# A linear-attention kernel with two MLPs: another order of VectorE's work beside the matmuls, and two weight loads split in four

### What does this kernel compute?

```python
def _attn_ref(r, k, v, w, u):                      # B=4, H=8, S=768, D=48
    state = np.zeros((B, H, D, D), dtype=np.float32)
    for t in range(S):
        kt, vt, rt, wt = (k[:, :, t], v[:, :, t], r[:, :, t], w[:, :, t])
        cur = np.einsum('bhd,bhe->bhde', u[None] * kt, vt)
        y[:, :, t] = np.einsum('bhd,bhde->bhe', rt, state + cur)
        state = wt[:, :, :, None] * state + np.einsum('bhd,bhe->bhde', kt, vt)
    return y

def _moe_ref(x, w_in, w_out):                      # 3072 x 384, inner 2048
    h = x @ w_in
    g = h * np.clip(h + 3.0, 0.0, 6.0) / 6.0
    return g @ w_out

def _moe2_ref(x, w1, w2, w3, w_out):               # inner 1024
    return ((x @ w1) * (x @ w2) @ w3) @ w_out
```

### Which lines change?

In the slots, DVE makes the gate of slot n+1 right behind g_lo of slot n, then the attention work of slot n, and only then the piece of weights. In the head, `scale(0, 3)` goes ahead of the `diag` mask and of `merge(0, 0)`, and `scale(0, 4)` ahead of `merge(0, 1)`. w_out2 and the first half of w3T are loaded in two parts each, part 0 of both first; the halves of `form_w34` come earlier on PE (seven of sixteen ahead of `attention(1, 0)`), and the copies of its results on ACT are placed to suit.

```diff
+            def load_quarter(i):
+                rows = slice(i * NF2 // 2, (i + 1) * NF2 // 2)
+                sp.dma_start(w_out2_sb[:, rows, :], w_out2[:, rows, :]).then_inc(w_out2_loaded[i], 16)
+                sp.dma_start(w3T_sb[0][:, rows, :], w3T[:, rows, 0:FF2 // 2]
                              ).then_inc(w3T_loaded[i], 16)
...
-            sp.dma_start(w_out2_sb[:], w_out2).then_inc(w_out2_loaded, 16)
-            load_w3T(0)
+            load_quarter(0)
+            load_quarter(1)
...
+            scale(0, 3)
+            merge(0, 0)
             nc.vector.tensor_copy(
                 diag[:], bmask[:].unsqueeze(1).unsqueeze(3).to_broadcast([P, PAIRS, C // E4, E4])
             ).then_inc(masks_made, 1)
-            merge(0, 0)
-            scale(0, 3)
+            scale(0, 4)
             merge(0, 1)
-            scale(0, 4)
             head_products_by_token(0)
...
+            gate(0)
             for n in range(SLOTS):
-                gate(n)
                 rest_of_gated(n)
+                if n + 1 < SLOTS:
+                    gate(n + 1)
+                if step_at(n):
+                    after(*step_at(n))
                 if W_HEAD + n < NW:
                     split_weight(W_HEAD + n)
-                if step_at(n):
-                    after(*step_at(n))
                 for g in split_at(n):
                     split_x(g)
...
             def form_w34(f, half):
-                if half == 0:
-                    pe.wait_ge(w3T_loaded[f // 4], 16)
-                    if f == 0:
-                        pe.wait_ge(w_out2_loaded, 16)
-                    if f >= 2:
-                        pe.wait_ge(w34_copied, f - 1)
+                if f == 0:
+                    pe.wait_ge(w_out2_loaded[half], 16)
+                    pe.wait_ge(w3T_loaded[half], 16)
+                elif f == 4:
+                    pe.wait_ge(w3T_loaded[2], 16)
+                if half == 0 and f >= 2:
+                    pe.wait_ge(w34_copied, f - 1)
...
             attention(0, 1)
+            form_w34(0, 0)
             attention(0, 2)
-            form_w34(0, 0)
+            form_w34(0, 1)
             attention(0, 3)
-            form_w34(0, 1)
+            form_w34(1, 0)
+            form_w34(1, 1)
             attention(0, 4)
-            form_w34(1, 0)
+            form_w34(2, 0)
             attention(0, TURN)
-            form_w34(1, 1)
+            form_w34(2, 1)
             attention(0, READ_A)
-            form_w34(2, 0)
+            form_w34(3, 0)
             attention(0, READ_B)
             attention(1, 0)
-            form_w34(2, 1)
-            form_w34(3, 0)
-            attention(1, 1)
             form_w34(3, 1)
             form_w34(4, 0)
-            attention(1, 2)
+            attention(1, 1)
             form_w34(4, 1)
             form_w34(5, 0)
+            attention(1, 2)
+            form_w34(5, 1)
+            form_w34(6, 0)
             attention(1, 3)
-            form_w34(5, 1)
-            for f in (6, 7):
-                form_w34(f, 0)
-                form_w34(f, 1)
+            form_w34(6, 1)
+            form_w34(7, 0)
+            form_w34(7, 1)
             pe.wait_ge(w34_copied, NF2 - 1)
             hidden(0)
             pe.wait_ge(w34_copied, NF2)
             hidden(1)
```

More of the change, by code:

```diff
@@ L242, in gated_linear_attention_two_mlps @@
         x2_stored = sem("x2_stored")
-        w_out2_loaded = sem("w_out2_loaded")
-        w3T_loaded = [sem(f"w3T_loaded{i}") for i in range(2)]
+        w_out2_loaded = [sem(f"w_out2_loaded{i}") for i in range(2)]
+        w3T_loaded = [sem(f"w3T_loaded{i}") for i in range(3)]
         w34_part = sem("w34_part")
@@ L424, in load_rk_over @@
                     load_r(p)
-            def load_w3T(i):
-                sp.dma_start(w3T_sb[i][:], w3T[:, :, i * FF2 // 2:(i + 1) * FF2 // 2]
+            def load_quarter(i):
+                rows = slice(i * NF2 // 2, (i + 1) * NF2 // 2)
+                sp.dma_start(w_out2_sb[:, rows, :], w_out2[:, rows, :]).then_inc(w_out2_loaded[i], 16)
+                sp.dma_start(w3T_sb[0][:, rows, :], w3T[:, rows, 0:FF2 // 2]
                              ).then_inc(w3T_loaded[i], 16)
@@ L443, in _ @@
             load_tok_over(2)
-            load_w3T(1)
+            sp.dma_start(w3T_sb[1][:], w3T[:, :, FF2 // 2:]).then_inc(w3T_loaded[2], 16)
             load_tok_over(3)
@@ L696, in _ @@
             merge(0, 2)
+            store_w34(0)
             merge(0, 3)
-            store_w34(0)
+            store_w34(1)
             merge(0, 4)
             turn_out(0)
-            store_w34(1)
+            store_w34(2)
             y_copy(0)
@@ L706, in _ @@
             move_x(1)
-            store_w34(2)
             split_weight(1)
             split_weight(2)
+            store_w34(3)
             split_weight(3)
-            store_w34(3)
+            split_weight(4)
+            store_w34(4)
             merge(1, 2)
-            split_weight(4)
             split_x(0)
             split_x(1)
-            store_w34(4)
+            store_w34(5)
             split_weight(5)
             merge(1, 3)
-            store_w34(5)
             split_weight(6)
+            store_w34(6)
             split_weight(7)
-            store_w34(6)
             split_weight(8)
```

### What did one profiled run look like?

The page is one execution under the profiler, slowest core; times in us unless marked ns, Lnnn a source line. Parts: engine busy times, 40 slices in busy tenths (PEclk is TensorE's granted clock), DMA queues, the critical chain, the costliest instruction groups (busy, mean ns, idle before and its releaser), DMA issues.

```text
span 950.3 us, 22910 instructions
## 1 busy us (share of the span) xinstructions
PE 916.1 (96%) x9992; PEld 825.0 (87%) x9992; DVE 566.0 (60%) x746; ACT 306.1 (32%) x508; POOL 254.0 (27%) x209
## 2 busy tenths in 40 slices
PE   7889989999999999999999999999999999999998
PEld 3556879999999999999899999998888888888887
DVE  5888878778878888878787873463322232222221
ACT  1224333333333434332424343453222222222222
POOL 0555535444444444535444400000000000000000
PEclk9999889999999999999999999999999999999999
DMA  9996333434343434343434210342020101000000
GB/s 291 318 299 207 101 102 102 126 101 127 101 127 101 127 101 126 104 124 102 126 102 126 83 29 28 105 143 94 1 67 1 67 0 65 2 31 4 1 34 33
DMA packets 62322, 93.29 MB, mean 98 GB/s; under 512 B 7895, under 2 KB 48430, under 8 KB 62094
## 3 DMA queue, kind: packets, MB, share of 16 engines
q1 hardware_dynamic: 59230, 88.16, 30.8%
q10 hardware_dynamic: 2992, 3.67, 1.3%
HBM read 76.07 MB, written 11.01 MB: 92 GB/s over the span
## 4 chain that ended last, share of the span: by engine, by line
PE 75%; DVE 15%; issue 3%; DMA 2%; ACT 2%; POOL 1%; SPq 1%; DVEq 0%; ACTq 0%
PE ps_acc L1057 10%; PE ps_acc L1059 9%; PE ps_acc L1058 9%; PE ps_h L1059 9%; PE ps_h L1057 9%; PE ps_h L1058 9%; PE ps_lv L1093 4%; PE ps_lv L1058 4%; PE ps_lv L1059 4%; PE ps_lv L1057 4%; DVE r_sb L789 3%; DVE k_sb L789 2%; DMA tok_a<-in_k 2%; PE ps_acc L1129 2%; DVE totals L789 2%
## 5 line engine op out<-in xcount | busy, mean ns | idle before, releaser
L568 ACT ACTIVATE g_hi<-gated 128x512 fp32r<-128x512 f32 x144 | 90.8, 631 | 408.5 <-DVE gated L958 284.1
L525 POOL TENSOR_TENSOR tok_a<-tok_a 128x384 f32<-128x384 f32 x126 | 159.7, 1293 | 227.4 <-DMA tok_a<-in_k 227.4
L1057 PE MATMUL ps_acc<-g_hi,w_out_hi 128*128 128x256 f32 x576 | 174.1, 302 | 0.7 <-DVE g_lo L966 0.7
L1058 PE MATMUL ps_acc<-g_hi,w_out_lo 128*128 128x256 f32 x576 | 165.7, 288 | 0.0
L1059 PE MATMUL ps_acc<-g_lo,w_out_hi 128*128 128x256 f32 x576 | 165.6, 287 | 0.0
L1057 PE MATMUL ps_h<-x_hi,w_in_hi 128*128 128x256 f32 x576 | 163.2, 283 | 0.6 <-DVE gated L958 0.6
L1058 PE MATMUL ps_h<-x_hi,w_in_lo 128*128 128x256 f32 x576 | 162.8, 283 | 0.0
L1059 PE MATMUL ps_h<-x_lo,w_in_hi 128*128 128x256 f32 x576 | 162.4, 282 | 0.0
L1039 DVE TENSOR_TENSOR gated<-gated,ps_lv 128x512 f32<-128x512 f32 x48 | 33.0, 688 | 186.2 <-PE ps_lv L1059 186.2
L966 DVE TENSOR_TENSOR g_lo<-gated,g_hi 128x512 fp32r<-128x512 f32 x96 | 83.6, 871 | 89.3 <-ACT g_hi L568 89.3
L1057 PEld LDWEIGHTS ps_acc<-g_hi,w_out_hi 128*128 128x128 f32 x576 | 112.2, 195 | 6.2 <-issue 2.0
(11 more groups left out here) (94 smaller groups left out, 1585.9 us busy)
## 6 DMA issues: line engine op xcount, KB each, us to landing
tok_a<-in_r SPq DMA_DIRECT2D x21, 768.0 KB
tok_a<-in_w SPq DMA_DIRECT2D x21, 384.0 KB
v_sb<-in_v SPq DMA_DIRECT2D x12, 384.0 KB, 4.1
x_scratch<-x_out SPq DMA_DIRECT2D x12, 384.0 KB, 4.5
x_in<-x_scratch SPq DMA_DIRECT2D x6, 768.0 KB, 5.8
tok_a<-in_k SPq DMA_DIRECT2D x22, 192.0 KB
w3T_sb<-in_w3T SPq DMA_DIRECT2D x2, 2048.0 KB, 16.9
out<-x_out SPq DMA_DIRECT2D x5, 768.0 KB, 4.0
```

The lines of the kernel that those rows point to most:

```text
L525: return nc.gpsimd.tensor_tensor(dst, x, y, ALU.mult)
L568: return nc.scalar.activation(dst, src, ACT.Copy, **scale)
L1057: nc.tensor.matmul(psum, hi, moving_hi, start=start, stop=False)
L1058: nc.tensor.matmul(psum, lo, moving_hi, start=False, stop=False)
```

### What were the times without the change?

| what | value |
| --- | --- |
| time, median of 3 runs (lowest to highest) | 948.47 us (944.15 to 948.57) |
| the profiled execution: its own time, its span | 952.06 us, 950.3 us |
| PE busy / DVE busy | 916.1 us / 566.0 us |
| ACT busy / GpSimd (POOL) busy | 306.1 us / 254.0 us |
| chain that ended last | PE 75%, DVE 15%, issue 3%, DMA 2%, ACT 2% |
| granted PE clock, 90 to 105, 130 to 200, 200 to 400, 400 to 600, 600 to 950 us | 0.77, 0.93, 0.99, 0.98, 1.00 |
| PE in the head: blocks of `form_w34` before `attention(1, 0)` at 50.93 us | 5 halves |
| three attention steps in the chain, slots after the wait that ended at 183.37 | 183.37, 190.27, 195.41 |
| the same, after the wait that ended at 230.96 | 230.96, 236.33, 241.47 |

### What happened to the run time?

Run time went down by 1.5%.

The changed kernel took 933.38 us, the median of 4 runs (930.96 to 934.99), beside 948.52 us for the kernel before (944.15 to 949.13): a ratio of 0.9847, with a 95% interval of 0.981 to 0.9884. That is 15.1 us less. The profiled execution of after took 930.96 us, its fastest; that of before took 952.06 us, above its median. The two traces therefore lie 21.1 us apart, and their differences are larger than those of the medians.

What follows compares the result with a forecast made beforehand. PE was taken to bound the kernel, waiting for VectorE where the change acts. The terms 3.0 + 0.9 + 3.2 + 3.5 = 10.6 us off gave 938 us, range 931 to 944.5.

Steps and rivals of the forecast that it cites:

- The head counts for nothing: Head: two form_w34 halves leave the 13.17 us block, some 5.3 us of PE, but PE merely idles earlier; counted at nothing.
- The other way that the prediction named, to 954 us: Before and in the slots: PE drops to half clock, POOL's shared port eats the filled gaps; about 954 us; slower 0.04.
- The filled gap in each slot: Later groups: VectorE's 0.70 us idle between gate and g_lo gets filled; 0.4 us credited eight times, 3.2 us.
- The wait before the turn: Slot 1: PE's 3.38 us wait for the scaling before the turn shortens by about 0.9 us.
- Slot 6: Longest merge wait, 4.0 us: slot 4's weight piece no longer delays the chain, so the merge comes 3.0 us earlier.
- The clock: Behind long waits PE runs at half clock, losing about 2.8 us in slot 6; shorter waits give 3.5 us back.

### Why was the prediction right, and where its sizes were off?

The forecast was 938 us, in a range of 931 to 944.5 us, and the time is 933.4 us. The gain was put at 10.6 us and is 15.1 us.

**The main cause.** VectorE's new order in the slots lets TensorE wait less for it, and shorter waits keep TensorE at full clock. With that order alone, and the old head, the kernel took 932.6 us; with the new head alone 950.9 us, no different from before (ratio 1.0015, 0.9982 to 1.0047).

Of the gain, about 6 us is clock: with the old order and TensorE kept busy during the waits by 120 matmuls that nothing reads, the kernel took 942.4 us, 5.3 us less than the kernel before on the same chip, and 0.9 us more were lost to fillers where no wait was. In that kernel's trace the fillers ahead of the turn (attention's transpose, in slot 1) also outlasted their wait by 2.1 us, so up to 8.3 us could be clock. The mean granted clocks speak for the lower figure: 0.9855 over nineteen runs of the kernel before and 0.992 over four of the kernel after are, as an estimate, (1 - 0.9855) x 948 = 13.7 us and (1 - 0.992) x 933 = 7.5 us of lost time at most, 6.2 us apart.

The other 9 us or so is shorter waiting. The two traces bear that out: behind the first gate TensorE idled 23.1 us before and 13.7 us after, 9.4 us less. The waits for merges (VectorE's placing of masked products) went from 15.0 to 9.0 us, with 0.8 us of a new wait for the state; the one before the turn from 3.4 to 0.7 us; two short ones of 0.6 and 0.7 us, for the first gate and for a g_lo, went altogether. That is 6.0 - 0.8 + 2.7 + 1.3 = 9.2 us.

**The head counts for nothing: right.** The prediction said that TensorE, relieved of two halves of the w3 w_out2 product, would only idle earlier, since the first gate hangs on VectorE, and VectorE on GpSimd's products by token. The last block shrank from 13.2 to 8.0 us, TensorE then waited 3.1 us (4.3 us with the head changed alone), and the first gate moved from 90.4 to 89.8 us. That 0.6 us isn't the head's work: in three traces with the old head the gate came at 88.7, 89.1 and 90.5 us. VectorE's earlier scalings ended, as said, in the wait for the token load: its products by token began at 25.07 instead of 25.33 us.

The other way that the prediction named, to 954 us, came true in its conditions and not in its price. TensorE did idle and fall to half clock before the slots (0.66 granted from 85 to 90 us), but it was back at 1.00 from 90 us on and came to the turn at 93.1 instead of 93.6 us. And VectorE's work did meet more of GpSimd's: in slots 0 to 5 its scalings took 16.9 instead of 15.2 us together and g_lo 5.8 instead of 5.2 us. That is 2.3 us, less than the idle time that the new order filled.

**The filled gap in each slot: right, and sized too low.** 0.4 us was credited in each of eight later groups, 3.2 us in all. The eight waits fell from 11.0 to 6.3 us, 0.6 us each, 4.7 us in all. With the gate alone moved they are nearly as short (0.7 to 1.2 us), and that kernel took 937.0 us: about 11 of the 15 us came with the gate's place, and 4.5 us more when the piece moved as well. That the gate would itself have to wait for the clip was right: VectorE idled 29.4 us less ahead of g_lo, and 47.1 us more ahead of the gate. Only 1.4 us of that lies ahead of 134 us.

**The wait before the turn: mis-sized, 0.9 us expected, 2.7 us found between these two traces.** Only the 0.9 us by which the scaling would start earlier was counted, and its three products were taken at their old length. They became shorter as well: 1.4 us instead of 3.0 us. The scaling now starts at 92.4 us and is nearly done when POOL begins its products by token at 93.3 us; before, it started at 94.0 us, beside them. With the weight piece left ahead of it and only the gate moved, the scaling started at 94.3 us, took 3.0 us again, and TensorE's wait stayed at 2.9 us. The old order doesn't always pay this, however. In the traces of the kernel with the new head alone and of the one with fillers, both with the old order, POOL began at 94.2 and 94.6 us, later than the scaling at 93.1 and 92.8 us, which then took 1.4 us; with the new head alone TensorE waited 0.5 us for it. So whether the scaling meets POOL's products changes from execution to execution, and how much of the 2.7 us the change is worth over many runs is open. The Trainium skill, in "SBUF — State Buffer", section "Who interferes with whom", says that a VectorE instruction with two SBUF inputs contends with a GpSimd instruction that reads SBUF. By that rule the gate, which has one input in PSUM, would be spared, and the trace agrees: it took 0.67 to 0.69 us throughout, while g_lo, with both inputs in SBUF, took 0.67 to 1.54 us. Such an instruction isn't always slow beside POOL, though: in the kernel before the scaling of k took 0.68 us, and that of r right behind it 1.48 us.

**Slot 6: the merge comes earlier, but TensorE does too.** The prediction took 3.0 us off the 4.0 us wait. The merge of slot 5 ended at 127.6 instead of 133.8 us, 6.2 us earlier, but TensorE had come 4.2 us earlier too (125.7 instead of 129.9 us), no longer held up in slot 1. VectorE is busy 9.96 and 10.00 of 10 us between 110 and 130 us: it now sets the pace there, and the waiting is spread, 0.8 + 0.8 + 2.0 = 3.6 us in slots 4 to 6: 0.4 us less where 3.0 us was forecast. What slots 0 to 6 gained lies in the turn's wait and in the clock, not here.

**The clock: right, and sized too low.** 3.5 us was set down, though the forecast itself put the loss at 2.8 us in slot 6 and at 1.5 us in each of some later slots, and named the half clock behind slot 1's wait without pricing it. The rows of before show 18 matmuls in 4.0 us behind the turn's wait, 2.2 us at full clock: 1.8 us. Slot 6 took 8.1 us, 5.3 after: 2.8 us. Four later stretches stood at 0.83 or 0.93. All of it went in the trace of after: behind the first gate TensorE was busy 11.1 us less for the same work (836.8 and 825.7 us). Over many runs the loss is smaller than in that one trace, about 6 us, because the kernel before doesn't lose it every time: its nineteen runs beside the experiments had granted clocks of 0.978 to 0.991; the one at 0.978 took 953.3 us, the four at 0.990 or 0.991 took 943.3 to 946.2 us. The kernel after stood at 0.991 to 0.993. Half clock can still come with the new order: with it alone, slot 6 took 6.8 us behind a wait of 2.8 us in one trace. Expecting the whole of one trace's loss back was an error in the forecast for the kernel with filled waits too (936 to 940 us, against 942.4 us), beside the fillers that overran at the turn.

**What stays open.** Why some waits of before were followed by half clock and others not: those of 1.4 and 1.5 us were, the one of 1.7 us was not, and neither were the 1.6 and 2.0 us waits of after. The length of the wait alone doesn't decide it in these traces. And what the piece of weights costs by itself: it was moved only together with the gate.

### What carries over to other kernels?

Where one engine makes a value in two steps with another engine's step between them, put the first step of the next value into that gap. It was worth 11 us of 948 here, though VectorE then idled more ahead of that step than it saved in the gap: what counts is the gap in the stretches where that engine sets the pace. Put work without a near deadline behind the work that the bottleneck waits for, and look at what the delayed work would run into: in one pair of traces a scaling that came 1.6 us earlier also ran in half its time, ahead of GpSimd's work instead of beside it. Look at such a spot in several executions, since it was ahead in two of the traces with the old order as well. Read the price of a wait on TensorE as the wait plus what the granted clock shows behind it, but take the clock's part from several runs, since a single trace can show nearly twice the usual loss.

### What did the runs show of the hardware?

- Behind four of the eight later waits of the kernel before, those of 1.4 to 1.5 us, the granted clock of TensorE went from 2.4 to 1.2 GHz for a time (0.83 in 10 us, 0.93 in 25 us); with the waits filled it stayed at 1.00. With waits of 0.3 to 1.6 us, one each eight slots, it stayed at 1.00 from 130 to 600 us.
- Adding 120 matmuls that nothing reads, 120 x 0.118 = 14 us of TensorE's time, made the kernel 5.3 us faster: they stood where it waited, and the clock stayed at 1.00.
- A product of 112x8 values took 0.16 us with GpSimd idle and 0.95 us beside GpSimd's work on SBUF; one of 112x512 took 0.68 us with GpSimd idle, and 0.68 or 1.48 us beside it.
